# Quotients and half-precision parts of the last attention pair on VectorE and ScalarE, in two column pieces

## The diff under test

GpSimd leaves out the last pair. VectorE multiplies numerator, scale and inverted denominator in one instruction, in two column pieces (384 and 192 columns), the first of them between the reciprocals; ScalarE makes the half-precision part of each piece and VectorE the remainder, ahead of `gate_scale`. TensorE and ScalarE wait for the new semaphore `last_split` beside `xsplit_done`, which now counts to 15.

```diff
+        RECIP = (0, 4 * S // 6, 5 * S // 6, S)
+        LAST = ((0, RECIP[1]), (RECIP[1], S))
+        X_LAST = xT[:, :, H // 2 - 1, N - S:N]
...
@@ GpSimd, cut_x
+                    if i == PAIRS - 1:
+                        break
...
@@ TensorE, first expert, fifth hidden tile
-                    pe.wait_ge(xsplit_done, PAIRS)
+                    pe.wait_ge(xsplit_done, PAIRS - 1)
+                    pe.wait_ge(last_split, 1)
                     pe.wait_ge(gate_cut, 1)
...
@@ ScalarE
-            act.wait_ge(xsplit_done, PAIRS)
+            for n, (n0, n1) in enumerate(LAST):
+                act.wait_ge(last_scaled, n + 1)
+                act.activation(X_LAST[:, 0, n0:n1], num[:, 1, n0:n1], ACT.Copy).then_inc(last_hi, 1)
+            act.wait_ge(xsplit_done, PAIRS - 1)
+            act.wait_ge(last_split, 1)
             for j in range(FC):
                 hidden_rows(0, 0, j)
...
@@ VectorE
-            for g in range(GP):
-                invert(PAIRS - 1, g, 1)
+            def last_quotients(n):
+                n0, n1 = LAST[n]
+                dve.wait_ge(recip_done, GP * (PAIRS - 1) + (1, GP)[n])
+                dve.wait_ge(num_ready, 2 * PAIRS)
+                dve.scalar_tensor_tensor(out=num[:, 1, n0:n1], in0=num[:, 1, n0:n1], scalar=xsc[:, 0:1],
+                                         in1=den[:, 1, n0:n1], op0=ALU.mult, op1=ALU.mult).then_inc(last_scaled, 1)
+
+            invert(PAIRS - 1, 0, 1)
+            last_quotients(0)
+            invert(PAIRS - 1, 1, 1)
+            invert(PAIRS - 1, 2, 1)
+            last_quotients(1)
+            for n, (n0, n1) in enumerate(LAST):
+                dve.wait_ge(last_scaled, n + 1)
+                dve.wait_ge(last_hi, n + 1)
+                ins = dve.tensor_tensor(X_LAST[:, 1, n0:n1], num[:, 1, n0:n1], X_LAST[:, 0, n0:n1], ALU.subtract)
+            ins.then_inc(last_split, 1)
             gate_scale()
```

More of the change, by code:

```diff
@@ L226, in moe_attention_kernel @@
         xsplit_done = sem("xsplit_done")
+        last_scaled, last_hi, last_split = sem("last_scaled"), sem("last_hi"), sem("last_split")
         vpart_done = sem("vpart_done")
@@ L286, in moe_attention_kernel @@
         SPLIT = {1: 0, 2: 1, 3: 2, 4: 3}
-        RECIP = (0, 4 * S // 6, 5 * S // 6, S)
         SPAN = SLOTS // 4
```

## The program it belongs to

```python
def _attn_ref(q, k, v, w_phi):                 # q, k, v: 4 x 8 x 576 x 64
    ...
    num = np.einsum('bhsf,bhfd->bhsd', q_p, kv)
    den = np.einsum('bhsf,bhf->bhs', q_p, z)[..., None] + 1e-06
    return (num / den).astype(np.float32)

def _moe_ref(x, w_gate, w1, w2):               # x: 2304 x 512
    logits = x @ w_gate
    ...                                        # 8 rounds of normalisation give P
    for e in range(E):                         # E = 8
        h = np.maximum(x @ w1[e], 0.0)         # w1[e]: 512 x 1024
        ye = h @ w2[e]
        out += P[:, e:e + 1] * ye
    return out.astype(np.float32)
```

## The kernel as it stood

| what | value |
| --- | --- |
| time, median of 3 runs | 2093.37 us |
| the profiled execution: time, span | 2093.2 us, 2091.4 us |
| granted TensorE clock, mean over the span | 0.989 |
| busy: TensorE, VectorE, ScalarE, GpSimd | 2034.6, 1018.5, 686.7, 180.4 us |
| TensorE's share of the chain that ended last | 95% |
| last pair on GpSimd, start and us: quotient | 251.92, 1.40 |
| scale; half-precision part; remainder | 253.42, 1.72; 255.21, 0.66; 255.96, 1.27 |
| first ScalarE instruction on a hidden tile | 257.27, after 9.33 us idle, released by GpSimd's remainder |
| gate scaling on VectorE | 251.67 to 254.21 us |
| GpSimd's work on the pair before the last | 245.42 to 250.73 us |

### One profiled run, no edit

How to read it: one execution, slowest core, us unless ns; L and a number is a source line. 1 busy time by engine, 2 the same in 40 slices (tenths; PEclk the granted TensorE clock), 3 DMA queues, 4 the chain that set the end, 5 groups by cost and what they waited for, 6 DMA issues and landing times.

```text
span 2091.4 us, 31604 instructions
## 1 busy us (share of the span) xinstructions
PE 2034.6 (97%) x12618; PEld 1210.3 (58%) x12618; DVE 1018.5 (49%) x1615; ACT 686.7 (33%) x1354; POOL 180.4 (9%) x183
## 2 busy tenths in 40 slices
PE   6999899999999999999999999999999999599998
PEld 5788655555555555555555555555555565467775
DVE  7888755544444444444444444434444434544343
ACT  3566443323333333332333333232233322122221
POOL 0553400000000000000000000000000000211110
PEclk9999999999999999999999999999999999799999
DMA  6233111122122112312211221221122240731610
GB/s 202 62 69 69 47 41 41 66 103 74 41 81 81 41 41 81 121 41 81 82 41 41 81 81 48 101 94 41 41 81 81 81 181 26 275 132 44 256 38 8
DMA packets 93104, 169.38 MB, mean 81 GB/s; under 512 B 60439, under 2 KB 60567, under 8 KB 89761
## 3 DMA queue, kind: packets, MB, share of 16 engines
q1 hardware_dynamic: 88960, 157.92, 21.5%
q0 software_dynamic: 4000, 9.45, 1.4%
HBM read 126.19 MB, written 44.83 MB: 82 GB/s over the span
## 4 chain that ended last, share of the span: by engine, by line
PE 95%; DVE 2%; issue 1%; DMA 1%; ACT 0%; POOL 0%; SPq 0%; POOLq 0%; DVEq 0%
PE ps L637 36%; PE ps L656 35%; PE ps L827 6%; PE ps L811 4%; PE ps L586 3%; PE ps L599 3%; PE ps L813 2%; PE ps L565 2%; PE ps L574 1%; PE ps L552 1%; PE ps L696 1%; PE ps L784 0%; DMA tau_sb<-in_moe_tau_dram 0%; PE ps L671 0%; DVE vmp L1142 0%
## 5 line engine op out<-in xcount | busy, mean ns | idle before, releaser
L637 PE MATMUL ps<-arena 128*128 128x384 f16 x4608 | 775.8, 326 | 3.8 <-ACT arena L926 3.4
L656 PE MATMUL ps<-arena 128*128 128x512 f16 x3456 | 770.9, 379 | 0.0
L637 PEld LDWEIGHTS ps<-arena 128*128 128x128 f16 x4608 | 450.8, 98 | 316.4 <-ACT arena L926 3.8
L656 PEld LDWEIGHTS ps<-arena 128*128 128x128 f16 x3456 | 338.6, 98 | 392.1 <-issue 1.9
L922 ACT ACTIVATE arena<-ps 128x384 f32<-128x384 f32 x384 | 188.5, 491 | 1029.6 <-PE ps L637 1016.9
L1202 DVE TENSOR_TENSOR arena<-arena 128x384 f16<-128x384 f32 x384 | 214.1, 558 | 317.7 <-ACT arena L926 316.7
L1257 DVE SCALAR_TENSOR_TENSOR arena<-ps,wt,arena 128x512 f32<-128x512 f32 x126 | 94.6, 751 | 436.1 <-PE ps L656 436.0
L926 ACT ACTIVATE arena<-ps 128x384 f16<-128x384 f32 x384 | 186.0, 484 | 0.0
L1093 DVE TENSOR_REDUCE wg<-arena 128x1 f32<-128x1024 f32 x128 | 154.9, 1212 | 29.6 <-DMA arena<-in_moe_w_dram 29.5
L1109 DVE SCALAR_TENSOR_TENSOR arena<-arena,wsc 128x1024 f16<-128x1024 f32 x124 | 158.5, 1278 | 0.8 <-ACT arena L896 0.6
L811 PE MATMUL ps<-arena 128*128 128x256 f16 x800 | 139.0, 278 | 5.3 <-DVE arena L1476 5.3
(11 more groups left out here) (201 smaller groups left out, 1184.7 us busy)
## 6 DMA issues: line engine op xcount, KB each, us to landing
arena<-in_moe_w_dram SPq DMA_DIRECT2D x32, 2048.0 KB, 8.9
split_weights<-arena SPq DMA_DIRECT2D x16, 2048.0 KB, 7.4
arena<-split_weights SPq DMA_DIRECT2D x8, 4096.0 KB
arena<-in_q_dram SPq DMA_DIRECT2D x16, 288.0 KB, 3.5
arena<-in_k_dram SPq DMA_DIRECT2D x16, 288.0 KB, 3.9
arena<-in_v_dram SPq DMA_DIRECT2D x1, 4608.0 KB, 15.3
x_rows<-arena SPq DMA_DIRECT2D x18, 256.0 KB, 2.5
arena<-in_v_dram SPq DMA_DIRECT2D x32, 128.0 KB, 2.4
```

The source lines that it names most:

```text
L637: last = pe.matmul(o, ring[:, slot, sw, FF * c + 128 * j:FF * c + 128 * j + 128], xT[:, sx, c, BLK * blk:BLK * blk + BLK], start=(n == 0), ...
L656: last = pe.matmul(ps[:, Y_PS + tt, :], hbuf[:, blk % 2, sh, f, 128 * tt:128 * tt + 128], ring[:, slot, 2 + sw, D * f:D * f + D], start=(n ...
```

## Measured

New time over old: 0.9969, so close to no change.

The changed kernel takes 2087.55 us (median of 11 runs, 2085.57 to 2090.31 us), where the kernel before, run beside it, takes 2094.56 us (11 runs). The ratio is 0.9969, with a 95% interval of 0.9960 to 0.9978: 6.5 us less, between 4.6 and 8.4 us. The time lies inside the forecast's range of 2087.4 to 2090.7 us, near its lower end, and the gain is above the 4.7 us forecast.

The account below looks back on a forecast made before the run. The serial chain from attention to the first expert was taken as the bound: 3.38 us of wait + 1.51 us of clock = 4.89 us, of which 4.7 us remain, giving 2088.8 us, range 2087.4 to 2090.7 us.

Parts of the forecast that it names:

- The serial chain as the bound: Attention to first expert: reciprocals end at 251.75 us, GpSimd's split at 257.23 us, then ScalarE starts; 4.89 us lost.
- the overlap: In the last pair, the first two thirds are scaled while other reciprocals run; ScalarE starts 3.6 us earlier in all.
- The added VectorE work ahead of the gate scaling: About 1.9 us more on VectorE; gate weights ready at about 255.2 us, before TensorE wants them at 256.8 us.
- a coincidence of ends: Gate scaling's 1.14 us one-column instruction ends as GpSimd's quotient ends; without GpSimd it should cost about 1 us less.
- The second bound behind the seam: VectorE's last weight cut moves from 275.52 to 272.6 us; TensorE wants the second layer at 272.4 us.
- 4.7 of the 4.9 us: At the second layer, 4.7 us of gain remain after VectorE's last weight cut; 3.7 us if the 1.14 us stays.
- The 1.51 us: Clock loss behind TensorE's wait: the next 12 matmuls take 3.50 us instead of 1.99 us, at 0.77 of the clock.
- The way to a slower time: Clock not rested at the hand-over falls later, for some 25 us, costing 6 us, ending at 2094.7 us; slower 0.03.

Follow-up runs that it names:

- the second comparison: The changed kernel, no edit, on another run of the chip, against the kernel before: ratio 0.9970 (0.9958 to 0.9982).
- the two altered kernels: The kernel before with the last pair in two column pieces on GpSimd, ratio 0.9999; the changed kernel with five more ScalarE copies restoring TensorE's wait, ratio 1.0000.

## Afterwards

### Why the prediction was right

**The main cause.** In the kernel before TensorE stood still for 3.4 us behind the fourth hidden tile of the first expert, until GpSimd had finished the last attention pair and ScalarE had read a tile, and ran at a lowered clock behind it (3.50 us for the next tile of 12 matmuls, instead of 2.1 us). The change takes both away. Shown by putting back the wait alone, with copies on ScalarE in the changed kernel: 3.54 us of wait, a slow tile of 3.68 us, and a ratio to before of 1.0000 (0.9991 to 1.0008). In the changed kernel the stretch from the first hidden matmul to the second layer, the seam, takes 25.46 us instead of 30.30 us, 4.84 us less.

**The serial chain as the bound: right.** The forecast let the last pair's release come 5.7 us after the first reciprocal's start; it came at 5.8 us, and ScalarE started at 5.87 us instead of 9.30 us, 3.43 us earlier where 3.6 us were forecast. VectorE's quotient pieces took 0.62 and 0.42 us, charged at 0.56 us, from a subtraction of the same width, and at 0.35 us, estimated from it: small misses, which TensorE did not feel.

**What makes the release earlier: the engines, not the overlap.** With the last pair in two pieces on GpSimd the time was that of before (ratio 0.9999); with it in one piece on VectorE and ScalarE the seam kept 4.42 of the 4.84 us. One instruction of 0.82 us, one copy of 0.68 us and one subtraction of 0.76 us stand for GpSimd's 1.40, 1.72, 0.66 and 1.27 us. The forecast didn't part the two; a reader of its sum could have thought the overlap essential.

**The added VectorE work ahead of the gate scaling: right.** The scaling ended 7.0 us after the first reciprocal's start, forecast 7.2 us, and TensorE wanted it at 8.8 us. The forecast read from a coincidence of ends that the 1.14 us of a one-column product was a standstill beside GpSimd's quotient and would vanish. It took 0.16 us. The cause is supported by a run of the changed kernel in which GpSimd did a useless product of two tensors beside the subtractions: the first of them took 1.50 us and both 1.77 us instead of 0.94 us. The Trainium skill, page "GPSIMD Engine Reference", section "1. Specifications", says that GpSimd shares its SBUF interfaces with VectorE and contends with VectorE instructions that have two SBUF inputs; the traces agree (the held instructions have two; the reciprocal, with one, took 2.55 us beside GpSimd's subtraction, where all sixteen of its size have a mean of 2.54 us), and they add that one begun 0.11 us before GpSimd's product was not held.

**The second bound behind the seam: right in effect.** The second layer also waits for VectorE's last weight cut. The forecast moved that chain forward by 2.9 us, to 0.2 us behind the moment at which TensorE wants the second layer, and so took 4.7 of the 4.9 us. Against the first reciprocal's start the cut came 3.3 us earlier. It ended at 275.35 us and the second layer began at 275.45 us. From the last group of hidden matmuls to the second layer it is 3.91 us in both kernels (271.54 to 275.45 us, 273.25 to 277.16 us), so the cut was close but cost TensorE nothing, and the seam gained 4.84 us.

**The size at the end: too small, and the range held by luck.** The forecast took 4.7 us off the 2093.37 us of three runs, and its range is a gain of 2.7 to 6.0 us from there. The kernel before, run beside the changed one, took 2094.56 us, and the gain was 6.5 us (4.6 to 8.4 us), with 6.3 us in the second comparison (ratio 0.9970): above that range of gains at the middle. The time fell inside the range because the three runs had come out 1.2 us low.

The term that was too small is the clock, as far as is known. The 1.51 us came from one execution. In five profiles of kernels in which TensorE idled for 3.37 to 3.54 us (three of the kernel before, two of altered kernels) the clock cost 1.44, 1.47, 2.72, 1.62 and 3.88 us at the seam, a mean of 2.2 us; over the three of the kernel before alone it is 1.9 us. Filling the wait of the kernel before with useless matmuls, which leaves the wait and takes away the low clock, made it 2.5 us faster (0.6 to 4.4 us). A mean granted clock of 0.986 or less came in 29 of 79 executions of before, in 7 of 23 of the two altered kernels that keep the idle wait, and in 1 of 62 of those in which it is shorter, filled or gone. At equal mean clock (0.990) before and changed differ by 4.5 us, over all by 6.2 us in the mean, 2094.1 to 2087.9 us. The wait and a clock term of 1.9 to 2.2 us make 5.2 to 5.6 us, inside the measured 4.6 to 8.4 us. Whether the rest up to 6.5 us is more than noise stays open: before against itself gave a ratio of 0.9995, 1 us, and low means of 0.987 and 0.988 come also in kernels whose clock held at the seam.

**The way to a slower time did not come.** It was a clock that falls later, in a denser stretch. In the changed kernel TensorE was granted 1.00 from 250 to 280 us in both profiles. Dips elsewhere, in attention and at 1745 to 1765 us, come in some executions of either kernel. They also spoil a comparison of two profiles: the changed kernel's profiled execution was only 3.5 us shorter, because attention had happened to reach the last pair 3.1 us later.

### What to carry to other kernels

Price a wait of TensorE by its length and by the clock behind it, and take the second from more than one execution: at this seam waits of 0.4 to 2.1 us cost their length and no more, each in one profile, and waits of 3.4 to 3.5 us cost 4.8 to 7.3 us. A short wait is not safe everywhere: near the program's end, among small matmuls, 1.1 us of wait was followed by a slow group in 7 of 13 profiles. When a serial chain ends on a slow engine, move it to faster engines first, and cut it into pieces only after: the pieces were worth 0.4 us here, on the slow engine nothing. Forecast a gain against a time from many runs: three runs were 1.2 us off here, a quarter of the gain. Compare two profiles between landmarks beside the change, not by span, and fill what remains with work that is already released: four tiles of logits and a third of a hidden tile put into waits of 0.8 and 1.1 us, with VectorE's gate scaling and two maxima moved into its waits, took off another 2.0 us by the profile.

### What the runs showed of the hardware

- At the seam, behind 7.96 us of dense matmuls, the granted clock held over waits of TensorE of 0.37, 0.78, 1.04 and 2.11 us (one profile each), and fell behind all five of 3.37 to 3.54 us; with the 3.4 us filled by 20 useless matmuls it held. Near the end, behind a wait of 1.1 us and 16 matmuls of 8 columns, the next 24 matmuls took 5.34 us in 6 profiles and 6.73 to 8.23 us in 7. The cost behind the waits of 3.37 to 3.54 us varied from 1.44 to 3.88 us, in the kernel before alone from 1.44 to 2.72 us. The Trainium skill, page "TensorE: Matmul & The Clock Gate", section "What's actually happening", says that the number of slow matmuls at a kernel's start varies between runs of one kernel; the traces show the same behind a wait in the middle of one: one slow tile (3.50 us) in one execution, two (3.20 and 3.61 us) in another.
- VectorE instructions with two tensors from SBUF that come due while GpSimd runs one with two tensors stand still until it ends: 1.14 us for one column, which takes 0.16 us alone; 1.50 us for a subtraction of 384 columns, which takes 0.55 us alone. Beside GpSimd's product of one tensor with a scale they did not: 0.16 us for the one column and 0.55 us for such a subtraction, while GpSimd's product took 2.09 us instead of 1.72 us.
- GpSimd's products of two tensors have a fixed part: the quotient took 1.40 us for 576 columns, 1.00 us for 384 and 0.59 us for 192, so 0.41 us per 192 columns and about 0.2 us besides.
